# The expert stage as a list of items of 224 rows, its output kept on chip and read by the last two layers

## What was changed

The capacity of a block is 224 rows instead of 256. VectorE makes a list of items (expert, block of slots, first position in sorted order), at least 8 and up to 14; items 0 to 8 run through one pipeline, later ones one at a time. The second expert layer is computed transposed (weights stationary, 224 tokens moving) and is evicted to the tile Y in SBUF, at the position of its tokens in the order sorted by expert; a later item overwrites the unused columns behind an earlier one. `ys_slots`, the gather, the gating before the last layers and their transposes are gone. The last two layers run in 3 blocks of 512 positions straight from Y, with the hidden width in two halves (`widen`, `narrow`), the output of four token tiles collected in four PSUM banks; the weights of the second half are loaded once the last stage has begun. The gate is applied at the last eviction, and GpSimd scatters the output rows to their tokens. Raw weights and low parts share a buffer in each of four slots, so a load starts once the layer that used the slot is done. The diff, cut to its core:

```diff
-CAP = 256
+CAP = 224
+HC = CAP // 2
 MAXOVF = B * S // (CAP + 1)
+NI = NE + MAXOVF
+BLK = 512
+NB = B * S // BLK
...
+        def weight_slot(i, raw_at):
+            there = place[0]
+            place[0] = raw_at
+            w_raw = sb(f"w_raw{i}", [P, 8 * DM])
+            place[0] = raw_at
+            w_lo = sb(f"w_lo{i}", [P, 8 * DM], F32R)
+            if there != raw_at:
+                place[0] = there
+            return w_raw, w_lo
...
+            load_rows(0, 0)
+            sp.wait_ge(s_items, 1)
+            e1 = item_word(sp, 0, 1, NE - 1)
+            sp.dma_start(up_proj(2), w1r[e1]).then_inc(s_rw[0], 16)
+            load_rows(item_word(sp, 1, 1, NI - 1), 1)
+            sp.dma_start(down_proj(3), w2r[e1]).then_inc(s_rw[1], 16)
+            sp.wait_ge(s_place, 16 * NT)
+            sp.dma_start(inv[:, :, :], inv_dram.rearrange("(j p) c -> p j c", p=P)).then_inc(s_inv, 16)
             def body(i, first, last):
                 for par in range(2):
+                    it = 2 * i + par
+                    sp.wait_ge(s_xp, it + 1)
+                    if not (last and par == 1):
+                        e2 = item_word(sp, 0, it + 2, NE - 1)
+                        load_rows(item_word(sp, 1, it + 2, NI - 1), par)
+                    sp.wait_ge(s_h, FT1 * it + FT1)
+                    if last and par == 1:
+                        sp.dma_start(up_proj(2), winr[0]).then_inc(s_rv[0], 16)
+                    else:
+                        sp.dma_start(up_proj(2 * par), w1r[e2]).then_inc(s_rw[0], 16)
+                    sp.wait_ge(s_y, KD * it + KD)
+                    if last and par == 1:
+                        sp.dma_start(down_proj(3), woutr[0]).then_inc(s_rv[1], 16)
+                    else:
+                        sp.dma_start(down_proj(2 * par + 1), w2r[e2]).then_inc(s_rw[1], 16)
+            over_items(sp, body)
...
+                sp.wait_ge(s_y, KD * m)
+                sp.dma_start(up_proj(0), w1r[em]).then_inc(s_mw, 16)
+                sp.dma_start(down_proj(1), w2r[em]).then_inc(s_mw, 16)
+            later_items(sp, item_count(sp), later)
+            sp.wait_ge(s_h2, 1)
+            sp.dma_start(up_proj(0), winr[1]).then_inc(s_rv[2], 16)
+            sp.dma_start(down_proj(1), woutr[1]).then_inc(s_rv[3], 16)
...
+            def layer2(it, slot, first):
+                for d in range(KD):
+                    o = psVD[:, d % 2, 0:CAP]
+                    if not (first and d < 2):
+                        pe.wait_ge(s_ye, KD * it + d - 1)
                     for f in range(FT1):
+                        if d == 0:
+                            pe.wait_ge(s_hlo, FT1 * it + f + 1)
+                        w = slice(f * DM + d * P, f * DM + (d + 1) * P)
+                        pe.matmul(o, w_hi[slot][:, w], ht_hi[:, f, :], start=(f == 0), stop=False)
+                        pe.matmul(o, w_hi[slot][:, w], ht_lo[:, f, :], start=False, stop=False)
+                        mm = pe.matmul(o, w_lo[slot][:, w], ht_hi[:, f, :], start=False, stop=(f == FT1 - 1))
+                    mm.then_inc(s_y, 1)
+            transpose_item(0, 0)
             def body(i, first, last):
                 for par in range(2):
+                    it = 2 * i + par
+                    pe.wait_ge(s_wlo, 8 * it + 4)
+                    layer1(it, 2 * par, first and par == 0)
+                    transpose_item(i + par, 1 - par)
+                    pe.wait_ge(s_wlo, 8 * it + 8)
+                    layer2(it, 2 * par + 1, first and par == 0)
+            over_items(pe, body)
+            def later(m):
+                for s in range(2):
+                    pe.wait_ge(s_mrow, 32 * (m - NE))
+                    mm = transpose_rows(0, s)
+                mm.then_inc(s_xp, 1)
+                pe.wait_ge(s_mwlo, 8 * (m - NE) - 4)
+                layer1(m, 0, False)
+                pe.wait_ge(s_mwlo, 8 * (m - NE))
+                layer2(m, 1, False)
+            n = item_count(pe)
+            with pe.If(n > NE):
+                pe.wait_ge(s_wlo, 8 * NE + 4)
+                layer1(NE, 0, False)
+                pe.wait_ge(s_wlo, 8 * NE + 8)
+                layer2(NE, 1, False)
...
+            def widen(m, a):
+                for f in range(FT1):
+                    n = FT2 * m + FT1 * a + f
+                    if n >= 4:
+                        pe.wait_ge(s_gf, n - 3)
+                    o = psS[:, f % 4, :]
+                    for c in range(KD):
+                        if a == 0 and f == 0:
+                            pe.wait_ge(s_ylo, KD * m + c + 1)
+                        if m == 0 and f == 0:
+                            pe.wait_ge(s_vlo, 8 * a + c + 1)
+                        w = slice(c * F1 + f * P, c * F1 + (f + 1) * P)
+                        cols = slice(m * BLK, (m + 1) * BLK)
+                        pe.matmul(o, w_hi[2 - 2 * a][:, w], y_hi[:, c, :], start=(c == 0), stop=False)
+                        pe.matmul(o, w_hi[2 - 2 * a][:, w], y_lo[:, c, cols], start=False, stop=False)
+                        mm = pe.matmul(o, w_lo[2 - 2 * a][:, w], y_hi[:, c, :], start=False, stop=(c == KD - 1))
+                    mm.then_inc(s_h2, 1)
+            def narrow(m, a):
+                for s in range(4):
+                    if m > 0 and a == 0:
+                        pe.wait_ge(s_ye2, 4 * (m - 1) + s + 1)
+                    o = psO[s]
+                    for f in range(FT1):
+                        if s == 0:
+                            pe.wait_ge(s_glo, FT2 * m + FT1 * a + f + 1)
+                        if m == 0 and s == 0 and f % 2 == 0:
+                            pe.wait_ge(s_vlo, 8 * a + 5 + f // 2)
+                        hs = slice(s * P, (s + 1) * P)
+                        w = slice(f * DM, (f + 1) * DM)
+                        pe.matmul(o, g_hi[:, f, hs], w_hi[3 - 2 * a][:, w], start=(a == 0 and f == 0), stop=False)
+                        pe.matmul(o, g_hi[:, f, hs], w_lo[3 - 2 * a][:, w], start=False, stop=False)
+                        mm = pe.matmul(o, g_lo[:, f, hs], w_hi[3 - 2 * a][:, w], start=False,
+                                       stop=(a == 1 and f == FT1 - 1))
+                    if a == 1:
+                        mm.then_inc(s_y2, 1)
+            for m in range(NB):
+                for a in range(2):
+                    widen(m, a)
+                    narrow(m, a)
...
+            def out_columns(it, at, d):
+                act.wait_ge(s_y, KD * it + d + 1)
+                nc.scalar.activation(Y[:, d, bass.ds(at, CAP)], psVD[:, d % 2, 0:CAP], ACT.Copy).then_inc(s_ye, 1)
...
+                    at = item_word(act, 2, it, B * S)
                     for f in range(FT1):
+                        hidden_hi(it, f)
                         if f % 2:
                             if f == 1:
+                                act.wait_ge(s_rw[0], 16 * (it + 2))
+                            hi_quarter(2 - 2 * par, f // 2, s_whi)
+                    xe_hi_part(it + 1)
+                    act.wait_ge(s_rw[1], 16 * (it + 2))
+                    hi_quarter(3 - 2 * par, 0, s_whi)
+                    hi_quarter(3 - 2 * par, 1, s_whi)
+                    out_columns(it, at, 0)
+                    hi_quarter(3 - 2 * par, 2, s_whi)
+                    out_columns(it, at, 1)
+                    hi_quarter(3 - 2 * par, 3, s_whi)
+                    out_columns(it, at, 2)
+                    out_columns(it, at, 3)
...
+            def block_hi(m):
+                if m > 0:
+                    act.wait_ge(s_h2, FT2 * m)
+                for c in range(KD):
+                    nc.scalar.activation(y_hi[:, c, :], Y[:, c, m * BLK:(m + 1) * BLK], ACT.Copy).then_inc(s_yhi, 1)
+            block_hi(0)
+            act.wait_ge(s_rv[1], 16)
+            for c in range(4):
+                hi_quarter(3, c, s_vhi)
+            act.wait_ge(s_inv, 16)
+            for m in range(NB):
+                for a in range(2):
+                    for f in range(FT1):
+                        act.wait_ge(s_gf, FT2 * m + FT1 * a + f + 1)
+                        nc.scalar.activation(g_hi[:, f, :], gf[:, f, :], ACT.Copy).then_inc(s_ghi, 1)
+                    if m == 0 and a == 0:
+                        for half in range(2):
+                            act.wait_ge(s_rv[2 + half], 16)
+                            for c in range(4):
+                                hi_quarter(half, c, s_vhi)
+                if m + 1 < NB:
+                    block_hi(m + 1)
+                for s in range(4):
+                    act.wait_ge(s_y2, 4 * m + s + 1)
+                    if m > 0 or s > 1:
+                        act.wait_ge(s_out[s % 2], 16 * (2 * m + s // 2))
+                    nc.scalar.activation(y_sb[s % 2][:, :], psO[s], ACT.Copy,
+                                         scale=inv[:, 4 * m + s, 1:2]).then_inc(s_ye2, 1)
...
+            def block_lo(m):
+                for c in range(KD):
+                    dve.wait_ge(s_yhi, KD * m + c + 1)
```

(194 more changed lines are left out.)

533 lines of the change are left out of this document (174 added, 359 removed).

## What the kernel has to compute

```python
x = attention(q, k, v, centroids)          # masked by clusters, 2 x 8 heads x 768 x 64 -> x [1536, 512]
logits = x @ w_gate                        # 8 experts
e = argmax(logits, axis=1)                 # one expert for each token
gate = softmax(logits)[token, e]
for e in range(8):                         # w1[e] 512 x 1024, w2[e] 1024 x 512
    x2[mask_e] = gate * (max(x[mask_e] @ w1[e], 0) @ w2[e])
h = x2 @ w_in                              # 512 x 2048
g = max(h, 0) + alpha * min(h, 0)
out = g @ w_out                            # 2048 x 512, out [1536, 512]
```

## Baseline

| | value |
|---|---|
| median of 3 runs | 881.55 us |
| the profiled execution, its span | 883.2 us |
| busy: PE / VectorE / ScalarE / GpSimd | 799.7 / 383.8 / 300.6 / 175.7 us |
| mean granted TensorE clock | 0.952 |
| granted clock in 350 to 375, 550 to 575, 575 to 600, 600 to 650 us | 0.78, 0.80, 0.86, 0.90 |
| PE busy of 25 us in 475 to 500 and in 575 to 600 us | 25.00, 13.13 us |
| second expert layer, matmuls of 512 columns on each of its 3 lines | 132 |
| wait of the overflow block's transposes for the load of its rows | 3.2 us |
| w1 or w2 of an expert, 2048 KB, issue to landing | 10.5 us (median) |
| cast of a quarter of 2048 KB: high part on ScalarE, low part on VectorE | 1057, 1220 ns |

### One profiled run, no edit

How to read it: one execution, slowest core, us unless ns; L and a number is a source line. 1 busy time by engine, 2 the same in 40 slices (tenths; PEclk the granted TensorE clock), 3 DMA queues, 4 the chain that set the end, 5 groups by cost and what they waited for, 6 DMA issues and landing times. The chain is left out here.

```text
span 883.2 us, 14341 instructions
## 1 busy us (share of the span) xinstructions
PE 799.7 (91%) x5357; PEld 749.7 (85%) x5358; DVE 383.8 (43%) x660; ACT 300.6 (34%) x467; POOL 175.7 (20%) x209
## 2 busy tenths in 40 slices
PE   4889999999999970988999998767999999999998
PEld 4789999999999960877889997657999898989896
DVE  4625444454454154545556663217424251515050
ACT  1434343443443240535445554225222131303020
POOL 2212212212211053000000000007313141404050
PEclk9889999999999995899999998796999999999999
DMA  5647657657647525466655652604000000000000
GB/s 117 135 96 169 138 126 163 144 121 169 139 90 216 159 74 193 156 223 240 240 209 183 219 203 95 238 26 143 1 24 2 24 0 24 0 24 0 24 1 24
DMA packets 77823, 100.96 MB, mean 114 GB/s; under 512 B 44616, under 2 KB 44616, under 8 KB 77768
## 3 DMA queue, kind: packets, MB, share of 16 engines
q1 hardware_dynamic: 74408, 89.20, 36.0%
q0 software_dynamic: 3360, 11.01, 3.5%
HBM read 59.30 MB, written 20.45 MB: 90 GB/s over the span
## 5 line engine op out<-in xcount | busy, mean ns | idle before, releaser
L500 PE MATMUL psVD<-Vp,PT 128*128 128x128 f32 x1152 | 148.4, 276 | 0.0
L500 PEld LDWEIGHTS psVD<-Vp,PT 128*128 128x128 f32 x1152 | 144.6, 192 | 0.5
L782 DVE TENSOR_REDUCE neg_max<-psM 128x1 f32<-128x768 f32 x90 | 86.2, 957 | 73.5 <-PE psM L474 73.5
L1475 PE MATMUL psS<-xe_hi,w_hi 128*128 128x256 f32 x384 | 110.0, 286 | 1.4 <-DVE xe_lo L1421 1.4
L1440 DVE TENSOR_SCALAR tmin<-psS,alpha_c 128x256 f32<-128x256 f32 x96 | 46.4, 484 | 147.1 <-PE psS L1477 146.9
L1476 PE MATMUL psS<-xe_lo,w_hi 128*128 128x256 f32 x384 | 109.9, 286 | 0.0
L1477 PE MATMUL psS<-xe_hi,w_lo 128*128 128x256 f32 x384 | 109.8, 286 | 0.0
L652 ACT ACTIVATE PT<-psS 128x768 f32<-128x768 f32 x96 | 76.4, 811 | 87.5 <-PE psS L492 87.5
L1362 POOL TENSOR_TENSOR g_lo<-gf,g_hi 128x256 fp32r<-128x256 f32 x96 | 70.8, 739 | 177.0 <-ACT g_hi L1399 177.0
L1120 DVE TENSOR_TENSOR w_lo<-raw,w_hi 128x1024 fp32r<-128x1024 f32 x78 | 92.4, 1220 | 31.1 <-ACT w_hi L1115 31.0
L1026 PE MATMUL psS<-xe_hi,w_hi 128*128 128x256 f32 x256 | 75.7, 296 | 12.8 <-issue 11.1
(11 more groups left out here) (188 smaller groups left out, 1325.2 us busy)
## 6 DMA issues: line engine op xcount, KB each, us to landing
raw<-in_moe_w SPq DMA_DIRECT2D x16, 2048.0 KB, 10.5
xs_slots<-zero SPq DMA_DIRECT2D x8, 832.0 KB
K<-Kh SPq DMA_DIRECT2D x32, 192.0 KB, 2.9
xe_n<-xs_slots SPq DMA_DIRECT2D x16, 256.0 KB, 9.8
ys_slots<-y_sb POOLq DMA_DIRECT2D x16, 256.0 KB, 5.7
raw<-in_moe_w_in SPq DMA_DIRECT2D x2, 2048.0 KB, 8.7
raw<-in_moe_w_out SPq DMA_DIRECT2D x2, 2048.0 KB, 11.5
Qn<-in_q SPq DMA_DIRECT2D x16, 192.0 KB, 5.1
```

Source lines behind the costliest of these rows:

```text
L500: mm = pe.matmul(psV[:, PVS * t:PVS * t + P], PT[par][:, c, t * P:(t + 1) * P], Vp[par][:, c, :], start=(c == 0), stop=(c == T - 1))
L782: nc.vector.tensor_reduce(neg_max[:, t:t + 1], ps[t % 2][:, 0:2, 0:HALF], AX.XY, ALU.max, negate=True).then_inc(s_nm, 1)
L1475: pe.matmul(o, w_hi[:, w], xe_hi[:, c, :], start=(c == 0), stop=False)
```

## Forecast, written ahead of the run

The prediction took TensorE to bound the kernel behind the attention. It summed 881.6 - 4 - 5 - 9 - 5 - 6 - 6 + 5 = 852 us, with a range of 834 to 906 us.

## Measured

The kernel now needs 5.1% less time.

The changed kernel takes 836.98 us (median of 4 runs, 832.95 to 839.9) against 882.82 us before (4 runs beside them): a ratio of 0.9485, 95% interval 0.9439 to 0.9532, so 46 us or 5% faster. The spans of the profiled executions are 883.2 and 836.4 us, 46.8 us apart.

| stretch | before, us | after, us | difference |
|---|---|---|---|
| start to the first expert matmul | 356.1 | 358.6 | +2.5 |
| expert stage, first to last matmul | 231.8 | 202.1 | -29.7 |
| last expert matmul to the first matmul of the last two layers | 16.0 | 2.5 | -13.5 |
| the last two layers, first to last matmul | 276.1 | 265.9 | -10.2 |
| last matmul to the end | 3.1 | 7.3 | +4.2 |

The account below looks back on a forecast made before the run.

Parts of the forecast that it names:

- loop stalls: Expert stage: TensorE stalls of 11.1 us, forecast to stay as before.
- the price of matmuls: Expert stage: 9 items cost 190 us against 195 before, at 0.11 us per 224 columns; some 4 us gained.
- prefetching the ninth block: Expert stage: the overflow block, unpipelined before, held TensorE 3.2 and 2.4 us; prefetched as a ninth item, it saves 5 us.
- The fear that 224 columns would run at a lower rate: Expert matmuls: float32r below 256 columns might cost two or more cycles each, above 1000 us; called a smaller chance, no number.
- 9 us of gap: Between the stages: store, gather and gating held TensorE 11.9 us, a cast takes about 3; 9 us saved.
- 5 us of lower clock: After the gap between the stages: some 5 us of lower clock saved as well.
- The wait for the low part: Between the stages: a cast of the first block from the on-chip tile, about 3 us, remains.
- fewer, wider matmuls: Last stage: 1152 matmuls of 256 columns (138 us) become 576 of 512 (132 us), saving 6 us.
- no transposes: Last stage: the 48 transposes go, saving 6 us.
- At the start: Before the first item: item list and positions on VectorE, mostly behind the scatter, add 3 us.
- The store as a scatter: End of the kernel: the last store done as a scatter adds 2 us.
- The way to the slower side: Expert stage: a second expert with 225 to 256 tokens adds an unpipelined item, about 53 us, near 905 us; slower overall 0.26.

## Review

### Why the prediction was right, and where it missed

It forecast 852 us with a range of 834 to 906, and faster; the kernel took 837 us. The direction was right, the gain was 46 us instead of 30. One step was left out of the sum that was worth 20 us, and the other steps together promised some 4 us more than they gave. That the time still fell inside the range, 3 us above its lower end, is partly luck: the range was drawn without this step, and one of the four executions lay below it (832.95 us).

**The main cause of the gain**, and the step that failed: the forecast left the stalls of TensorE in the expert stage where they were: it called them loop stalls, counted the 11.1 us of one of their two rows (3.1 us more stand in the other) and let them stay. They were the price of code that is jumped over. Before, TensorE skipped the code of the overflow blocks, about 700 instructions (twice 152 matmuls with their weight loads, and waits), behind each of the first seven experts. Five of these jumps stalled it, for 14.2 us in all, and a lower clock followed the two longest stalls, of 3.6 and 3.1 us. The two that cost nothing are those in the loop's second pass, over code that had been jumped over once already. With that code taken off TensorE alone, and nothing else changed, the kernel before took 861.8 us instead of 881.8; with it taken off every other engine and left on TensorE it took 883.1 us. The other way round, a never-taken jump over 688 instructions behind each item lifted the changed kernel from 837 to 892 us. The change makes the ninth block an item like the others, placed after the loop, so nothing is skipped between items. This is 20 of the 46 us, and the forecast had none of it. The label was wrong: only one of the seven stalls, of 1.95 us, stood at the loop's jump back, and with the skipped code dropped the same loop ran without any.

**The rest of the expert stage.** Forecast were 4 us by the price of matmuls (its own sum, 195 - 190, gives 5) and 5 us by prefetching the ninth block. The stage lost 29.7 us; less the 21.3 us by which it shrank when only TensorE's skipped code was dropped, 8.4 us are left if the parts add up, in line with the forecast. Of these, 5.2 us are the overflow block's own waits (2.8 us for its rows, 2.4 us for their low part, measured with that code dropped), which are gone. The fear that 224 columns would run at a lower rate was wrong: they cost 0.11 us, as estimated (0.112 us, which puts the matmuls at 193 us and their gain at 2 us). With items of 256 rows the changed kernel took 848.9 us, so the smaller item is worth 12 us within the new code; against before it gains far less, by the sum of prices (no run shows it alone), since the second layer there moved 512 columns at a time.

**The gap between the stages.** Forecast 9 us of gap and 5 us of lower clock, measured 13.5 us of gap. The wait for the low part came out at 2.5 us, with 3 forecast; the forecast priced the gap by its longest wait, 11.9 us, where 16.0 us passed between the matmuls of the two stages, transposes and casts included. With a gap of 12.3 us put back the kernel took 849.4 us: 9.9 us of gap and 2.2 us in the layers behind it; before, 28 matmuls behind the gap stood 0.21 us apart instead of 0.12, which is 2.5 us. So the lower clock, put at 5 us, was put too high.

**The last two layers.** Forecast 12 us (fewer, wider matmuls 6, no transposes 6), measured 10.2 us by the two timelines. The some 2 us of lower clock lie in this stretch too, so some 8 us are left for the two terms. No run took this part apart.

**What was added.** At the start 3 us were forecast and 2.5 measured, and other runs agree: the first expert matmul starts at 353.9 to 356.1 us in four traces with the old code there, at 357.2 to 358.7 us in five with the new one and 224 rows. The store as a scatter was put at 2 us; the tail grew by 4.2 us, from 3.1 to 7.3 us. That this is the scatter by GpSimd is read from the timelines and was not tested alone.

**The way to the slower side** was a tenth item. It did not come: each expert line shows 288 matmuls, 9 items of 32.

### What to carry to other kernels

Idle time that a profile puts down to nothing, at the start of a block of work, can be the price of code that is jumped over in front of it: count the instructions between the branch and its target on the engine that bounds the kernel, and place rare code behind the hot loop rather than inside it. Test it by dropping the skipped code on that engine alone; this needs no other change. And price such a stall with the clock behind it: with the long jump 34 us of stalls came with 17 us more busy time for the same matmuls, at a granted clock of 0.91 instead of 0.99.

### What the runs showed of the hardware

- The cost of a skip is far from proportional to its length. Behind each of the first eight items a never-taken branch over 1, 144 and 344 matmuls (2, 288 and 688 instructions) took the changed kernel from 837.0 to 839.0, 839.6 and 892.4 us. The first two rises are no more than the spread of the runs.
- Code that had been passed once was cheap to jump over again: in the kernel before the jumps behind the fifth and the sixth expert, in the second pass of the loop, stalled nothing, and from 464 to 518 us no packet moved on the instruction queue. With the jump over 688 instructions the queue moved 11 packets from 464 to 534 us, and all eight jumps stalled.
- The packets on the instruction queue rise with it (31, 38 and 53, of 16.4 KB each). The Trainium skill, "Advanced Engine Details and Errata", section "ISA Cache", gives lines of 16 KB or 256 instructions, and 128 KB on TensorE. The packet size here agrees. By these figures, an estimate, a skip of 288 instructions spans one to two lines and one of 688 about three, and 128 KB are 2048 instructions, where one pass of the loop has at least 2 x 2 x (200 + 144) = 1376 with the shorter block and 2 x 2 x (200 + 344) = 2176 with the longer one. Either a jump that is too long or a loop that no longer fits would agree with the times; no run varied the one without the other, and which it is stays open.
- Behind a stall of 3.6 us TensorE's clock fell from 2.4 to 1.2 GHz: soon after it matmuls of 256 columns stood 0.22 us apart, 0.12 us at full clock. Behind one of 3.1 us the granted clock was 0.50 from 536 to 541 us; behind five of 1.0 to 2.0 us it stayed at 1.00.
- The price from start to start is 0.112, 0.120 and 0.23 us for 224, 256 and 512 columns of float32r, at full clock. A wide matmul is thus a little cheaper for each column: 0.50, 0.47 and 0.45 ns.
